# A weighted seven-tap sum over tokens: part of one tap's products on ScalarE, part of the addition of two taps on VectorE

**Profiler page.** The page is one execution under the profiler, slowest core; times in us unless marked ns, Lnnn a source line. Parts: engine busy times, 40 slices in busy tenths (PEclk is TensorE's granted clock), DMA queues, the critical chain, the costliest instruction groups (busy, mean ns, idle before and its releaser), DMA issues.

```text
span 536.8 us, 12449 instructions
## 1 busy us (share of the span) xinstructions
PE 516.5 (96%) x4060; PEld 474.2 (88%) x4060; DVE 438.3 (82%) x879; ACT 262.9 (49%) x561; POOL 217.9 (41%) x191
## 2 busy tenths in 40 slices
PE   6899999999999999999999999999999999999992
PEld 5799988999999568999999899999899999999992
DVE  6999999999999556677778878788877788778874
ACT  2144344444444644555565455555555655555551
POOL 5997888888881201511123311133211221112210
PEclk9999999999999999999999999999999999999998
DMA  8556677765420994430000620001610001000111
GB/s 260 176 183 180 201 240 223 215 193 178 134 90 1 279 212 121 99 99 31 29 29 29 154 71 29 29 31 53 140 63 29 29 29 60 29 29 29 41 49 36
DMA packets 36395, 55.48 MB, mean 103 GB/s; under 512 B 3212, under 2 KB 29068, under 8 KB 34696
## 3 DMA queue, kind: packets, MB, share of 16 engines
q1 hardware_dynamic: 36240, 54.76, 33.4%
q10 hardware_dynamic: 120, 0.28, 0.2%
HBM read 36.68 MB, written 11.01 MB: 89 GB/s over the span
## 4 chain that ended last, share of the span: by engine, by line
PE 88%; DVE 4%; ACT 3%; DMA 2%; issue 2%; POOL 0%; ACTq 0%; SPq 0%; DVEq 0%; POOLq 0%
PE bank L983 31%; PE bank L757 19%; PE bank L985 14%; PE bank L963 10%; PE bank L788 3%; PE bank L799 3%; ACT xcT L590 2%; PE bank L825 1%; PE bank L899 1%; DVE prod L1107 1%; DMA x_raw<-in_x 1%; PE bank L920 1%; DVE h_lo L1389 1%; DMA w1e<-in_moe_w 1%; PE bank L875 1%
## 5 line engine op out<-in xcount | busy, mean ns | idle before, releaser
L983 PE MATMUL bank<-w2s,h_hi 128*128 128x384 f32 x896 | 270.5, 356 | 0.2 <-DVE gs L1372 0.2
L985 PE MATMUL bank<-w2s,h_lo 128*128 128x192 f32 x896 | 224.7, 251 | 0.0
L1389 DVE SCALAR_TENSOR_TENSOR h_lo<-bank,h_hi 128x512 fp32r<-128x512 f32 x224 | 154.8, 691 | 51.3 <-ACT h_hi L710 28.9
L710 ACT ACTIVATE h_hi<-bank 128x512 fp32r<-128x512 f32 x224 | 133.9, 598 | 120.5 <-PE bank L963 120.1
L985 PEld LDWEIGHTS bank<-w2s,h_lo 128*128 128x128 f32 x896 | 170.7, 191 | 9.4
L983 PEld LDWEIGHTS bank<-w2s,h_hi 128*128 128x128 f32 x896 | 169.1, 189 | 3.8 <-DVE gs L1372 0.5
L521 POOL TENSOR_TENSOR y_all<-y_act 128x192 f32<-128x192 f32 x55 | 32.9, 598 | 233.8 <-ACT y_act L704 233.8
L757 PE MATMUL bank<-ident,prod 128*128 128x128 f32 x1020 | 119.5, 274 | 1.9 <-DVE prod L1107 1.8
L1107 DVE TENSOR_TENSOR prod<-x_raw,bank 128x1536 f32<-128x1536 f32 x70 | 119.9, 1746 | 1.2 <-DMA x_raw<-in_x 1.1
L757 PEld LDWEIGHTS bank<-ident,prod 128*128 128x128 f32 x1020 | 111.9, 140 | 8.3 <-issue 4.5
L963 PE MATMUL bank<-cT,gs 128*128 (+1 forms) x224 | 93.4, 418 | 1.8 <-DVE h_lo L1389 1.7
(11 more groups left out here) (132 smaller groups left out, 378.8 us busy)
## 6 DMA issues: line engine op xcount, KB each, us to landing
x_raw<-in_x SPq DMA_DIRECT2D x13, 1344.0 KB, 5.9
out<-y_all SPq DMA_DIRECT2D x27, 384.0 KB, 2.3
sw<-in_moe_w SPq DMA_DIRECT2D x8, 768.0 KB, 8.6
cT<-eT_hi SPq DMA_DIRECT2D x32, 112.0 KB, 2.3
cT<-eT_lo SPq DMA_DIRECT2D x32, 112.0 KB, 2.3
w_raw<-in_weight_gen SPq DMA_DIRECT2D x14, 224.0 KB, 8.3
sw2b<-in_moe_w SPq DMA_DIRECT2D x1, 3072.0 KB, 19.7
sw2a<-in_moe_w SPq DMA_DIRECT2D x2, 768.0 KB, 8.2
```

The lines of the kernel that those rows point to most:

```text
L710: nc.scalar.activation(h_hi[:, fc % 4, :], p_h[fc % 2][:, :], ACT.Relu).then_inc(hi_sb, 1)
L983: nc.tensor.matmul(y_bank(par, s)[:, 0:2 * D], h_hi[:, fc % 4, s * P:(s + 1) * P], w2s[:, fc, :], start=(fc == 0), stop=False)
L985: mm = nc.tensor.matmul(y_bank(par, s)[:, D:2 * D], h_lo[:, fc % 4, s * P:(s + 1) * P], w2s[:, fc, 0:D], start=False, stop=(fc == FC - 1))
L1389: nc.vector.scalar_tensor_tensor(h_lo[:, fc % 4, :], p_h[fc % 2][:, :], 0.0, h_hi[:, fc % 4, :].bitcast(F32), ALU.max, ALU.subtract).then_ ...
```

**Starting point.**

| | before |
|---|---|
| median of 3 runs | 538.04 us |
| the profiled execution's own time | 538.63 us |
| its span | 536.8 us |
| TensorE (PE) busy | 516.5 us, 96% |
| VectorE (DVE) busy | 438.3 us, 82% |
| ScalarE (ACT) busy | 262.9 us, 49% |
| GpSimd (POOL) busy | 217.9 us, 41% |
| 60 to 80 us: PE, DVE, ACT, POOL busy | 20.00, 19.96, 8.83, 16.89 us |
| one product on VectorE, 128 x 1536 (L1107) | 1,746 ns, 70 of them |

**Reference program.**

```python
w = np.exp(weight_gen - np.max(weight_gen, axis=-1, keepdims=True))
w = w / (np.sum(w, axis=-1, keepdims=True) + 1e-09)      # (4, 3584, 8 heads, 7)
x_unf = x_pad[:, idx, :].reshape(B, S, K, H, group)      # 7 shifted copies, 24 columns a head
out = np.einsum('bshk,bskhg->bshg', w, x_unf)            # tokens x 192
```

**Change tried.** ScalarE makes the products of tap 4 for the first three of a chunk's eight tokens, one operation for each token and head (24 columns, the weight as a scale per partition), eight of them ahead of the copy logT and sixteen ahead of the copies back. VectorE makes the other five tokens of that tap, and adds the last two tokens of tap 3 to those of tap 4. TensorE leaves out three of tap 3's twelve blocks. The weights of tap 4 are normalised a second time, into the tile that GpSimd's weights lie in.

```diff
+ACT_TOK, SUM_TOK = 3, 2
...
-        w_pool, o = at("w_pool", o, [P, 2, J * H, K - KV])
+        w_pool, o = at("w_pool", o, [P, 2, J * H, K - KV + 1])
...
                 wait_for(sp, last_tap, c - 1)
+                wait_for(sp, act_tap, c - 1)
...
-                ws = w_pool[:, par, :, k - KV:k - KV + 1].broadcast_to([P, J * H, G])
+                ws = w_pool[:, par, :, k - KV + 1:k - KV + 2].broadcast_to([P, J * H, G])
...
+            def products(c, par, lo, hi):
+
+                if lo == 0:
+                    act.wait_ge(x_in[par], 8 * (c - par) + 16)
+                    if isinstance(c, int) and c == 0:
+                        act.wait_ge(halo_in, 2 * nb * 16)
+                    act.wait_ge(w_two, c + 1)
+                    wait_for(act, term, KV * c)
+                k = KV - 1
+                for j in range(lo, hi):
+                    for h in range(H):
+                        a = j * H + h
+                        op = nc.scalar.mul(prod[:, k, a * G:(a + 1) * G], x_raw[:, par, k * D + a * G:k * D + (a + 1) * G],
+                                           w_pool[:, par, a, 0:1])
+                if hi == ACT_TOK:
+                    op.then_inc(act_tap, 1)
...
                     xT_evac(c - 1)
+                if live(c):
+                    products(c, par, 0, 1)
+                if live(c - 1):
                     act.wait_ge(logT_ps, c)
...
                     w_exps(c + 1, 1 - par)
+                if live(c):
+                    products(c, par, 1, ACT_TOK)
                 if live(c - 1):
                     x_evac(c - 1, 1 - par, 0)
...
-                for n in range(XB):
+                for n in range(XB - SUM_TOK * D // P if src == KV - 2 else XB):
...
+                    pe.wait_ge(act_tap, c + 1)
                     pe.wait_ge(last_tap, c + 1)
...
+                wait_for(dve, act_tap, c - 1)
                 e = taps(w_exp[:, par, :], KS)
-                nc.vector.tensor_tensor(w_pool[:, par], e[:, :, KV:K], p_wr.unsqueeze(2).broadcast_to([P, J * H, K - KV]),
+                nc.vector.tensor_tensor(w_pool[:, par], e[:, :, KV - 1:K], p_wr.unsqueeze(2).broadcast_to([P, J * H, K - KV + 1]),
                                         ALU.mult).then_inc(w_two, 1)
...
-                xs = x_raw[:, par, k * D:k * D + JD].rearrange("p (a g) -> p a g", g=G)
-                ws = p_w5[:, :, k:k + 1].broadcast_to([P, J * H, G])
-                nc.vector.tensor_tensor(prod[:, k, :].rearrange("p (a g) -> p a g", g=G), xs, ws, ALU.mult).then_inc(tap if k < KV - 1 else last_tap, 1)
+                lo = ACT_TOK if k == KV - 1 else 0
+                xs = x_raw[:, par, (k + lo) * D:k * D + JD].rearrange("p (a g) -> p a g", g=G)
+                ws = p_w5[:, lo * H:, k:k + 1].broadcast_to([P, (J - lo) * H, G])
+                nc.vector.tensor_tensor(prod[:, k, lo * D:].rearrange("p (a g) -> p a g", g=G), xs, ws, ALU.mult).then_inc(tap if k < KV - 1 else own_tap, 1)
+                if k < KV - 1:
+                    return
+                dve.wait_ge(own_tap, c + 1)
+                dve.wait_ge(tap, (KV - 1) * (c + 1))
+                v = slice((J - SUM_TOK) * D, J * D)
+                nc.vector.tensor_tensor(prod[:, k, v], prod[:, k, v], prod[:, k - 1, v], ALU.add).then_inc(last_tap, 1)
```

More of the change, by code:

```diff
@@ L212, in mixed_experts @@
         halo_set, halo_in = sem("halo_set"), sem("halo_in")
+        act_tap, own_tap = sem("act_tap"), sem("own_tap")
         x_in = [sem("x_in0"), sem("x_in1")]
```

**Predicted.** TensorE and VectorE were both taken as nearly gapless at 11.6 us a chunk. A 0.7 us TensorE delay minus 0.34 us saved gives 0.36 us a chunk, 4.7 us over 13 chunks: 543 us, range 536.6 to 556.

**After the run.** New time over old: 1.0068, so slower.

The changed kernel takes 540.67 us (median of 6 runs, 539.54 to 543.27) against 537.20 us (6 runs, 536.52 to 539.17): a ratio of 1.0068, with a 95% interval from 1.0044 to 1.0091. It is slower by 3.5 us; 543 was forecast, with a range of 536.6 to 556. The profiled execution took 539.54 us, the fastest of its six, and its span is 537.7 us; the traces of the two kernels therefore differ by less than their medians do (538.63 us for the profiled execution before).

A forecast was written before the change was run, and what follows sets the result against it.

The forecast's parts named there:

- The price of a product: ScalarE, chunk stage: a 24-column product with a pointer costs 0.19 to 0.22 us; at 0.20 us, 24 take 4.8 us.
- Which idle time can take it: ScalarE's idle time before the logT copy and the first two copies back, 1.19 + 2.21 = 3.40 us, absorbs products; 1.4 us remain.
- How much reaches TensorE: Exponential dT ends 1.4 us later; 0.71 us absorbed, 0.7 us delays TensorE; minus 0.34 us saved, 0.36 us a chunk.
- The late logT copy "strikes VectorE": The later logT copy on ScalarE also delays VectorE, whose maximum is just in time (0.6 us of waiting in ten chunks).
- VectorE is "about even": VectorE gives up 3/8 of one product, gains a 384-element addition, a wait and wider weight operation; stays near 11.5 us.
- The way to a faster end: Small products overlap so well that 24 fit ScalarE's 3.40 us idle time; shorter streams give 536.7 us; chance of faster 0.13.

**Why the prediction was right, and which terms of it were off.**

The forecast was 543 us, slower, with a range from 536.6 to 556; 540.67 us was measured, against 537.20. The main cause is the one forecast. In a chunk ScalarE now has to place 24 small products ahead of its copies back of the transposed sum, sixteen of them right before these copies; the copies start late, TensorE waits 0.45 us for them before one group of transposes, and a chunk takes 11.84 instead of 11.61 us. What shows it: with the same 24 operations, but the last eight of them put behind the first two copies back, the chunk took 11.60 us and the kernel 536.51 us, 0.9970 of the kernel before (0.9953 to 0.9987) where the change as made is at 1.0068. The forecast was 2.3 us too high; 0.8 us of this is its starting point, 538.04 us for the kernel before.

Point by point:

- **The price of a product.** Forecast 0.19 to 0.22 us, from the starts of larger operations with and without a pointer operand. Measured 0.205 us from start to start, 4.9 us for 24. Right, but in part by luck: the rows that the forecast named make 0.22 us (0.08 us for 24 columns, and 0.14 us for the pointer, 0.41 less 0.27); the 0.20 us that the sum used is not worked out there, and 0.22 would have meant 11 us more and not 4.7. The Trainium skill, "ScalarE: Activation LUTs", in the section "What ACT_TABLE_LOAD costs", gives 186 ns plus 0.833 ns a column, 93 ns more for a pointer operand, and an overlap of 93 ns between neighbours; worked out for 24 columns, that is an estimate of 299 ns for one and 206 ns from start to start. The trace agrees: 297 to 338 ns for one, and 205 ns.
- **Which idle time can take it.** ScalarE had 3.40 us of idle time ahead of the copies back, so 4.9 us do not fit there. That held: the idle time went to zero. But it waits elsewhere as well, 2.0 us a chunk before it copies out the sum. ScalarE was not full; the products stood at the wrong place.
- **How much reaches TensorE.** Forecast: the exponential dT ends 1.4 us later, 0.7 us of that delays TensorE, and less the saving this is 0.36 us a chunk. Measured: 0.23 us. The wait that the profile shows is another one: TensorE waits for the copies back, since the transposes have only two buffers to write to. That wait is 0.45 us, and 0.14 us more lies within the group of transposes (0.79 us from its start to the next group, 76.76 to 77.55, against 0.65 before, 74.85 to 75.50). Less the 0.32 to 0.34 us that three blocks are worth, this leaves 0.25 to 0.27 us. The path through dT would have held TensorE nearly as long: without the wait for the copies, it would have come to the transposes that read dT at about 76.96 us (an estimate: 76.76 less 0.45, plus 0.65), and dT was done at 77.50. No run separates the two; both come from the same late row of products. The term was too large by half: 4.7 us in 13 chunks, where the trace has 2.21 us in eleven and 0.32 us back at the end.
- **The late logT copy "strikes VectorE".** VectorE's waits for logT did rise, from 0.6 to 1.6 us in ten chunks, but they did not set the time: with the last eight products moved back, the first eight still stood before logT, VectorE did not wait for it at all, and the chunk was at 11.60 us. This step failed.
- **VectorE is "about even".** From the start of its last product in a chunk to the next chunk's maximum of the weights it took 2.28 us before (74.50 to 76.78) and 2.41 us after (76.26 to 78.67): 0.13 us more. That did not set the time of the change as made, but it forbids a gain in the steady chunks: with eight products moved behind the copies, and also with three wide operations in place of the 24, the chain of waits ran over VectorE's products, and the steady chunk, over six chunks, was 11.61 us, as in the kernel before. Of the 0.34 us that TensorE saved, some 0.2 to 0.3 us a chunk became waiting, most of it before the group of transposes that needs VectorE's addition.
- **The first chunk was not in the sum.** Of the 2.84 us by which the chunk stage ends later, 0.95 us is there before the first slot sums. In the first chunk VectorE's addition meets GpSimd's and takes 1.24 us instead of 0.56, and TensorE starts its last group of that chunk at 19.67 instead of 18.93 us. In the kernel with ScalarE's products but without the addition, the first slot sums come only 0.15 us later than before. That this loss filled part of the gap left by the term that was too large is luck. The 2.84 us agree with the medians, which differ by 3.5 us (the ratio's interval is 2.4 to 4.9 us), but the two profiled executions differ by 0.9 us only: 0.36 us comes back where TensorE waits for a weight load before the expert layer, and from there to its end the profiled execution before took 321.7 us against 320.1, which the change does not explain.
- **The way to a faster end.** It was said to need products that fit into the 3.40 us of idle time, with 536.7 us. It came about by order: 536.51 us with the eight products moved back, against 538.53 for the kernel before in those runs. There, about 1 us is seen in the trace (last slot sums at 178.74 instead of 179.71 us), from the first chunks and the last and not from the steady ones. By the ratios of medians, that kernel and the one with three wide products end 1.6 and 1.4 us below the one before. The trace with three wide products ends its chunk stage 0.13 us later all the same, because TensorE's clock fell in it: the granted clock was 0.61 from 19 to 21 us and 0.53 from 21 to 23, the lower of its two levels (1.2 and 2.4 GHz) for most of that time, after TensorE had waited 1.69 us for VectorE's addition, and the 24 transposes of that group took 4.30 us instead of 2.81. In three other kernels with the same wait (1.61 to 1.69 us) the clock stayed at 1.00, and this execution, 539.16 us, was the slowest of its ten.

**What to carry to other kernels.**

When work is given to an engine that is half idle, ask between which of its instructions the idle time lies, and who waits for the next one: 24 operations fitted into ScalarE's chunk, but only with eight of them behind the copies that TensorE needs. Price small operations by the distance of their starts, not by their durations (0.205 against 0.313 us here). And before taking work off the engine that the chain of waits names, look at the runner-up: VectorE waited only 0.6 us in ten chunks of 11.61 us before, so a third of a microsecond saved on TensorE brought next to nothing once VectorE's own work grew by 0.13 us.

**What the runs showed of the hardware.**

VectorE's addition, with both operands in SBUF, did not get done beside GpSimd's addition of two SBUF operands in these traces; it ended only after that one had ended. The first chunk of the kernel after, in the timeline:

```profile
15.66 3.44 POOL L476 TENSOR_TENSOR prod<-prod 128x1536 f32<-128x1536 f32 x1
...
18.28 1.24 DVE L1141 TENSOR_TENSOR prod<-prod 128x384 f32<-128x384 f32 x1
```

GpSimd ends at 19.10 us and VectorE at 19.52, 0.42 us later. In the other three kernels with the addition it ended 0.41 us after GpSimd's as well (19.66 after 19.25, 19.67 after 19.26, 20.08 after 19.67), though it began 0.83 to 0.84 us before GpSimd's end in two of them and 0.24 us before it in the third. In the second chunk it began 0.12 us before GpSimd's end in two kernels and took 0.56 us, ending 0.44 us after; in later chunks the two do not meet, and it takes 0.56 us. VectorE's products, whose weights lie in PSUM, took 1.74 to 1.76 us throughout, beside GpSimd's work or not. The Trainium skill, "SBUF — State Buffer", says in "SBUF: two separate sides" that the pair of ports which VectorE and GpSimd share is held for a whole instruction, also against a VectorE instruction with two SBUF inputs, and that the other engine blocks fully; the four traces agree, with 0.41 to 0.42 us left after GpSimd's end. No run here isolates it by moving GpSimd's addition.
